# The V sums move ahead by one group's scores on TensorE, and their copy ahead of the third exponentials on ScalarE

**Profile.** The page is one execution under the profiler, slowest core; times in us unless marked ns, Lnnn a source line. Parts: engine busy times, 40 slices in busy tenths (PEclk is TensorE's granted clock), DMA queues, the critical chain, the costliest instruction groups (busy, mean ns, idle before and its releaser), DMA issues.

```text
span 572.4 us, 10014 instructions
## 1 busy us (share of the span) xinstructions
PE 537.6 (94%) x3192; PEld 425.4 (74%) x3193; DVE 323.0 (56%) x533; ACT 291.7 (51%) x482; POOL 129.3 (23%) x194
## 2 busy tenths in 40 slices
PE   3867999999999999999999999989999999999994
PEld 3355777688887778888878888757788888888873
DVE  4558866576776666654546676585645222147721
ACT  4458556666677666654534566424544122156420
POOL 5467222222332222100000010003223122124211
PEclk9879999999999999999999999999999999999998
DMA  9759983443335332232523920108916311116300
GB/s 235 111 132 222 268 219 94 108 105 101 89 88 162 87 94 68 81 102 76 182 74 106 366 81 1 73 20 316 365 40 259 111 37 55 37 37 242 131 19 24
DMA packets 88747, 71.79 MB, mean 125 GB/s; under 512 B 34439, under 2 KB 71303, under 8 KB 88712
## 3 DMA queue, kind: packets, MB, share of 16 engines
q1 hardware_dynamic: 85112, 63.21, 38.8%
q0 software_dynamic: 2560, 7.61, 4.0%
q10 hardware_dynamic: 1040, 0.52, 0.3%
HBM read 64.63 MB, written 7.08 MB: 125 GB/s over the span
## 4 chain that ended last, share of the span: by engine, by line
PE 82%; DVE 6%; ACT 3%; issue 3%; DMA 3%; SPq 2%; DVEq 0%; POOL 0%; POOLq 0%; ACTq 0%
PE ps L1244 41%; PE ps L1556 10%; PE ps L1527 9%; PE ps L1238 5%; PE ps L1534 5%; PE ps L1561 5%; PE ps L1322 2%; PE ps L1302 2%; PE ps L1311 1%; DMA qst<-in_q_dram 1%; SPq L320 1%; DMA vwin<-vsum 1%; DVE sc L881 1%; PE ps L1278 1%; DVE gf L963 1%
## 5 line engine op out<-in xcount | busy, mean ns | idle before, releaser
L1244 PE MATMUL ps<-wo_hi,g_hi 128*128 128x512 f32 x192 | 78.4, 408 | 0.0
L1244 PE MATMUL ps<-xhi,wi_hi 128*128 128x512 f32 x192 | 76.4, 398 | 1.2 <-DVE xlo L871 1.1
L1244 PE MATMUL ps<-wo_hi,g_lo 128*128 128x512 f32 x192 | 75.2, 392 | 0.0
L1244 PE MATMUL ps<-xhi,wi_lo 128*128 128x512 f32 x192 | 75.0, 391 | 0.0
L1244 PE MATMUL ps<-wo_lo,g_hi 128*128 128x512 f32 x192 | 74.8, 390 | 0.0
L1244 PE MATMUL ps<-xlo,wi_hi 128*128 128x512 f32 x192 | 74.8, 390 | 0.0
L1527 PE MATMUL ps<-w1s,xs_hi 128*128 (+1 forms) x240 | 61.5, 397 | 1.9 <-issue 1.8
L915 DVE TENSOR_TENSOR wo_lo<-wo,wo_hi 128x512 fp32r<-128x512 f32 x48 | 42.9, 894 | 22.2 <-ACT wo_hi L638 20.9
L963 DVE TENSOR_TENSOR gf<-ps,sig 128x512 f32<-128x512 f32 x48 | 33.2, 691 | 35.5 <-ACT sig L679 35.4
L1527 PEld LDWEIGHTS ps<-w1s,xs_hi 128*128 128x128 f32 x240 | 43.9, 188 | 11.6 <-issue 3.2
L965 DVE TENSOR_TENSOR g_lo<-gf,g_hi 128x512 fp32r<-128x512 f32 x48 | 33.5, 697 | 33.0 <-ACT g_hi L687 33.0
(11 more groups left out here) (215 smaller groups left out, 968.9 us busy)
## 6 DMA issues: line engine op xcount, KB each, us to landing
wi<-in_moe_w_in_dram SPq DMA_DIRECT2D x48, 256.0 KB, 3.6
wo<-in_moe_w_out_dram SPq DMA_DIRECT2D x48, 256.0 KB, 2.7
over_xhi<-in_moe_w_dram SPq DMA_DIRECT2D x10, 1024.0 KB, 7.0
over_xlo<-in_moe_w_dram SPq DMA_DIRECT2D x20, 512.0 KB, 6.5
vwin<-in_v_dram SPq DMA_DIRECT2D x20, 192.0 KB, 4.0
qst<-in_q_dram SPq DMA_DIRECT2D x12, 256.0 KB, 5.6
vst<-in_v_dram SPq DMA_DIRECT2D x6, 512.0 KB, 7.3
x_rows<-x SPq DMA_DIRECT2D x12, 256.0 KB, 3.3
```

Source lines behind the costliest of these rows:

```text
L1244: last = pe.matmul(dst, lhs[x], rhs[y], start=start and i == 0, stop=stop and i == 2)
```

**Starting point.**

| what | before |
|---|---|
| median of three runs | 572.83 us |
| the profiled execution's own time | 574.1 us |
| its span, first to last instruction | 572.4 us |
| mean granted TensorE clock | 0.986 |
| PE busy | 537.6 us (94%) |
| DVE busy | 323.0 us (56%) |
| ACT busy | 291.7 us (51%) |
| POOL busy | 129.3 us (23%) |
| share of PE in the chain of waits | 82% |
| first of the three V loads, issue begins | at 3.41 us |
| PE's wait for the broadcast of the sums | 4.13 us, until 33.36 us |
| granted clock, 6.5 to 16.9 us and 21 to 29.2 us | 1.00 |

**Computes.**

```python
k_sum = k.reshape(B, H, nb, block, D).max(axis=3)
v_sum = v.reshape(B, H, nb, block, D).mean(axis=3)
...
mask_l = np.abs(pos[:, None] - pos[None, :]) < window
scores_s = scale * np.einsum('bhsd,bhnd->bhsn', q, k_sum)
...
a = np.exp(scores_all)
a = a / (np.sum(a, axis=-1, keepdims=True) + 1e-09)
v_all = np.concatenate([v, v_sum], axis=2)
return np.matmul(a, v_all).astype(np.float32)
...
h = x @ w_in
g = h * (1.0 / (1.0 + np.exp(-1.702 * h)))
return (g @ w_out).astype(np.float32)
```

**Modification.** On PE the first pair of V sums is issued after the first query's transposes, ahead of the first group's scores, behind a wait for the constants (`cst`). The second and third pair follow the first and second group's scores, where the first and second stood. On ACT the copy of the sums stands ahead of the third group's exponentials. No instruction but the one wait is added, and none is dropped.

```diff
@@ act @@
                 if i % 2 == 0 and i + 2 < FAST:
                     query(i // 2 + 1, 0)
-                exponent(i)
                 if i == 2:
                     act.wait_ge(vs_ps, ST)
                     act.copy(vsum[LOC:KEYS, :], ps[0:NSUM, 7, :]).then_inc(vs_sb, 1)
+                exponent(i)
@@ pe @@
             for n in range(ST // 2):
                 keys(n)
             query(0, 0)
+            pe.wait_ge(cst, 1)
+            values(0)
             for i in range(FAST):
...
                 if i % 2 == 0 and i + 2 < FAST:
                     query(i // 2 + 1, 0)
-                if i < ST // 2:
-                    values(i)
+                if i + 1 < ST // 2:
+                    values(i + 1)
```

**Effect.** New time over old: 0.9946, so faster.

| | before | after |
|---|---|---|
| median | 573.56 us (12 runs) | 570.48 us (12 runs) |
| range | 571.06 to 575.52 us | 568.75 to 573.34 us (eleven of the runs) |
| the profiled execution's own time | 574.1 us | 573.34 us |
| its span | 572.4 us | 571.6 us |
| mean granted clock in it | 0.986 | 0.986 |

The ratio of after to before is 0.9946, interval 0.9926 to 0.9965: 3.1 us faster (of 573.56), between 2.0 and 4.2. One execution of after, of 1862.38 us, was disturbed and is left out of the ratio.

A forecast was written before the change was run, and what follows sets the result against it. The first 34 us were taken as bound by the chain of V sums, ACT's copy, broadcast and first context product. Copy order 1.6 us plus clock about 0.9 gave 2.5: 572.8 - 2.5 = 570.3 us, range 569.0 to 571.9.

The forecast's parts named there:

- the main mechanism: First 34 us: V sums, ACT's copy, broadcast, first context product form a chain; an earlier copy moves all that follows.
- The term for the clock: 16.9 to 21 us: clock may stay up, second pair taking 1.90 instead of 3.21 us; 1.3 us at seven tenths, about 0.9.
- the prediction's first step: Last pair runs before the third scores, so ACT copies the sums at 25.25 instead of 26.86: 1.6 us.
- The first pair in PE's idle stretch: The first pair, at 17.86 before, fits into PE's 4.15 us wait before 15.91, if its V rows have landed.
- the landing of the first V rows: Load issued at 3.41, slowest of three took 8.6 us, so landing at 12.0 us or before.
- The rival: First V rows land near 15, first scores 2.3 us late, clock still low: about 573.6 us; chance of slower 0.04.
- the pair's price at half clock: The two halves of a pair of V sums on PE take 3.21 us at half clock, 1.90 at full.
- The broadcast keeps its 5.77 us: Broadcast of the V sums to the window buffers takes 5.77 us, as before the change.
- The shift reaches the end: PE's order and the loads behind hang on the same chain, so the 2.5 us shift was expected to reach the end.

**Why the prediction was right, and which of its steps were not.**

The kernel became 3.1 us faster (interval 2.0 to 4.2); 2.5 us were forecast. That the forecast 570.3 us lie so close to the measured 570.48 is in part the base: it was counted from 572.83, the median of three runs, and the kernel before took 573.56 in twelve, from which 2.5 us less is 571.1. The direction, the size and the main mechanism held. The term for the clock did not come, and the length of one transfer, taken from one trace, did not repeat.

**The main cause: the broadcast of the V sums starts earlier, and for that both halves of the change are needed.** The copy of the sums on ACT started at 24.99 and 25.06 us in two traces of the changed kernel, 26.86 before. Some 0.3 us of this is the whole stretch starting earlier (first scores at 15.59 and 15.61 instead of 15.91), so the order is worth 1.5 to 1.6 us, as the prediction's first step had it. With PE's order changed alone the kernel took 573.52 us against 573.86 of the kernel before in 29 runs, with ACT's alone 573.38 (ratios 0.9991 and 0.9993, both intervals across 1). Either of these could still be up to 1.5 us faster by its interval. The two together gave 3.1 and, in a second set of runs, 3.7 us, far more than the sum of the parts, 0.8 us by the medians. The traces show why. With PE's order alone the sums are ready but ACT copies them 1.6 us after it was free, behind the exponentials; with ACT's alone it stands 1.24 us for sums that PE has not finished. The start of the broadcast is the later of two things, and moving one leaves the other.

**The first pair in PE's idle stretch: right.** The prediction put the landing of the first V rows at 12.0 us or before, from the slowest of three landings. With the change PE started the pair at 11.81, after a wait of 0.37 us for the rows, and ended it 1.9 us before the first scores could start. The rival, V rows near 15 us and 2.3 us lost, did not come about (its 573.6 us stood without a sum; 572.8 + 2.3 - 1.6 gives 573.5).

**The clock around the second pair: the step that failed.** The prediction gave seven chances in ten that a pair in the idle stretch would keep the clock up in 16.9 to 21, and counted 0.9 us for it. The granted clock was 0.62 and 0.58 there with the change, 0.58 without, and the second pair took 3.00 and 3.22 us against 3.21. It stayed at 1.00 in one trace, that with PE's order alone, whose work on PE is the same up to there and where the pair took 1.90. So 1.9 us of work in a wait of 4.1 don't settle the clock; it came out either way with the same program up to there. The execution that kept it also had the shorter wait behind the first pair, 1.55 us against 1.91 in both others, so it is open whether this is chance or that wait. The forecast also took 3.21 us for the pair's price at half clock, though the clock moved within that stretch (0.58 on the mean); where it was low earlier, with ACT's order alone, the pair took 3.61. The Trainium skill, page "TensorE: Matmul & The Clock Gate", section "What's actually happening", calls the number of slow matmuls at the start of a kernel run-variable. The traces agree and show it later in a kernel too, at 16.9 to 21 us, with 0.62, 0.58 and 1.00 for the same work.

**The broadcast keeps its 5.77 us: the number did not repeat.** It took 3.74 and 3.49 us with the change, 4.77 with PE's order alone, 3.96 with ACT's alone, and at most 4.3 in the kernel before with 24 transposes added on PE behind the issue of the broadcast (issue at 27.08, used at 31.40). The one trace of before is the only one of six above 4.8. The prediction took a single transfer for a constant. Since the last of these kernels is the one before, unedited up to the transfer, and starts it nearly when before does (27.45), the 2.0 us between 5.77 and 3.74 are most likely the luck of one execution and not a gain. That leaves the step itself standing, that the change does not lengthen the broadcast, with two transfers of the changed kernel to show it. Why the transfer varies stays open.

**What the prediction left out: the clock behind the wait.** It set the wait of 4.13 us down as slack. But PE came out of it at 1.2 GHz, and took 4.15 us from the first context product to the second, where with the change, after a wait of 0.53 us, it took 2.35 (PE had also stood 0.98 and 1.18 us for POOL shortly before, and kept its full clock). Waits of 3.13 and 1.96 us (one half of the change each) also left it slow, with 4.15 and 3.75 us; 0.53 and 0.27 did not. Half of this is given back to the other engines: by the fourth context product 0.9 us is left, in both traces of the changed kernel and in that of the kernel before with 24 transposes in PE's wait. The sum of what the traces support is then 1.6 us of order and up to 0.9 us of clock, 2.5 us, of which the second is not secured by the timed runs: with PE kept at work in the wait alone, the kernel was 0.5 us faster, between 1.5 faster and 0.6 slower, and the added work may itself have cost 0.4 to 0.8 us. The remaining 0.6 us lie within the interval of the result. That this adds up to the forecast is partly chance, as a clock term of 0.9 us that did not come was replaced by another of the same size that was not foreseen.

The timed runs allow an estimate of how the gain divides, since each has its mean granted clock. In 29 runs of the kernel before, a straight line through time and clock falls by 0.20 us for 0.001 more clock; in 17 runs of the changed kernel by 0.45 us. The changed kernel's mean clock is 0.0034 higher, worth 0.7 us by the first slope and 1.5 by the second, and its mean time is 3.0 us lower, so 1.4 to 2.3 us are left at equal clock. By the first slope the same reckoning leaves 0.4 and 0.3 us for the two halves alone and nothing for the kept clock alone. This goes with the two terms above, but a line through runs is no experiment.

**The shift reaches the end: right for the median, not for every execution.** At the routing, at 369 us, the lead was 3.9 us in one trace of the changed kernel and 2.2 in the other. The first kept only 0.8 us of it to the end: it stood, through ACT, for the second expert's weights, whose last load came 13.09 us after its issue, and the eight matmuls behind that wait took 3.68 us instead of 2.09. The second lost 2.4 us when the clock fell ahead of the feed-forward layer. Both are losses by an idle PE and the clock behind it. How often they occur is not shown: the lowest of the eleven runs that count is 568.75 us, and the first of these two traces, with 573.34, is the highest.

**What to carry to other kernels.**

Where a transfer is started by a copy on one engine that waits for sums on another, look at both sides before moving either: the start is the later of the two, and each half alone was worth nothing here that could be told from the noise. A wait of TensorE need not be free just because the engine has nothing to do; read the granted clock of the stretch behind it, and count in what the work there would take at full clock. And a duration that occurs once in one trace is a sample: the range of a forecast should let it move, and the trace of a changed kernel should be compared with its median before its stages are believed.

**What was not expected of the hardware.**

The same program on PE kept its clock in one execution (1.00 in 16.9 to 21) and lost it in two (0.62, 0.58). The mean granted clock over the timed runs was 0.9870 for before (29 runs) and 0.9904 for the changed kernel (11 and 6 runs): at two levels, half and full, that is 14.9 against 11 us per execution at 1.2 GHz (2 x (1 - mean) x 572). One broadcast of 192 KB within SBUF, with two loads of queries issued 1.07 us behind it each time, took between 3.49 and 5.77 us.
